# Swapping the stationary and the moving operand of the experts' second product, and dropping the transposes behind it

### Which function is being tuned?

```python
N, D, E, F = (2304, 512, 8, 1024)
...
logits = x @ w_gate
...                       # greedy assignment, at most N // E = 288 tokens per expert
for e in range(E):
    mask = assigned == e
    h = np.maximum(x[mask] @ w1[e], 0.0)
    out[mask] = h @ w2[e]
```

### Which lines change?

The activations of `e_down` are now stationary, 96 tokens by 128 features, and 512 columns of the weight move. A step has 9 matmuls of 512 columns in three banks, where it had 12 of 288 in four. The banks hold rows, which ScalarE copies straight to `o_row` in the stage `out`. The stage `out_rows`, the tile `oT` and the transposes are gone, and GpSimd scatters all three groups of an expert in the stage `out`, at the end of that expert in the plan. An expert has 60 yields in the plan where it had 71 (68 for the first). The constants that pace the side work stay.

```diff
--- before.py
+++ after.py
@@ -208,9 +208,6 @@
         plan.append(("turn_x", k, d, *on_bank(b, "ex_lo", k * DT + d + 1)))
         have.add(("turn", k, d))
 
-    def write_rows(k, g, b):
-        plan.append(("out_rows", k, g, *on_bank(b, "o_row", k * SG + g + 1)))
-
     routing = (None for k in range(E) for _ in route(k))
     loading = load_weights()
 
@@ -227,9 +224,6 @@
     def expert(k):
         for f in range(F2T + 1):
             if f < F2T:
-                if k and 2 <= f < SG + 2:
-                    write_rows(k - 1, f - 2, (f + 1) % 2)
-                    yield
                 ready("split_e", k * PIECES + (1 if f < F2T // 2 else 3), 1)
                 b, before = on_bank(f % 2, "e_lo", k * F2T + f + 1)
                 for part in range(4):
@@ -246,11 +240,11 @@
             if f:
                 f1 = f - 1
                 ready("split_e", k * PIECES + DT + f1 // 2, 1)
-                for o in range(DT):
-                    plan.append(("e_down", k, f1, o))
+                for g in range(SG):
+                    plan.append(("e_down", k, f1, g))
                     yield
-                    if f == F2T and o in (1, 3) and k < E - 1:
-                        turn(k + 1, 2 + o // 2, o // 2)
+                    if f == F2T and g < 2 and k < E - 1:
+                        turn(k + 1, 2 + g, g)
                         yield
         put("out", k)
 
@@ -262,8 +256,6 @@
     for k in range(E):
         for _ in expert(k):
             beside()
-    for g in range(SG):
-        write_rows(E - 1, g, g % 2)
     return plan
 
 
@@ -331,7 +323,6 @@
         xg = sb("xg", [SLOTS, 2, SG, D], f32, top)
         xgT_hi, xgT_lo = (sb("xgT_" + n, [P, DT, CAP], f32r, top) for n in ("hi", "lo"))
         e_hi, e_lo = (sb("e_" + n, [P, 2, CAP], f32r, top) for n in ("hi", "lo"))
-        oT = sb("oT", [P, DT, CAP], f32, top)
         o_row = sb("o_row", [SLOTS, SG, D], f32, top)
         before = sb("before", [P, P], bf16, top)
         place_c = sb("place_c", [P, PLACE_AT[-1]], f32, top)
@@ -402,8 +393,8 @@
         x_turned, ex_hi, ex_lo = (sem(n) for n in ("x_turned", "ex_hi", "ex_lo"))
         ew_hi, ew_lo_dve, ew_lo_pool = (sem(n) for n in ("ew_hi", "ew_lo_dve", "ew_lo_pool"))
         e_up_done, e_hi_done, e_lo_done, e_down_done = (sem(n) for n in ("e_up_done", "e_hi_done", "e_lo_done", "e_down_done"))
-        oT_kept, o_turned, o_kept = (sem(n) for n in ("oT_kept", "o_turned", "o_kept"))
-        bank_freed_by = {"ex_lo": ex_lo, "o_row": o_kept, "e_lo": e_lo_done}
+        o_kept = sem("o_kept")
+        bank_freed_by = {"ex_lo": ex_lo, "e_lo": e_lo_done}
 
         bank_qk = lambda n: bank[n % 2 if n < ALONE else 5]
         bank_s = lambda n: bank[2 + n % 2 if n < ALONE else 6]
@@ -634,14 +625,6 @@
                         done = t.transpose(bank[b][:, g * SLOTS:(g + 1) * SLOTS], xg[:, k % 2, g, d * P:(d + 1) * P],
                                            ident[:SLOTS, :SLOTS])
                     done.then_inc(x_turned, 1)
-                elif stage == "out_rows":
-                    g, b, freed = more
-                    t.wait_ge(bank_freed_by[freed[0]], freed[1])
-                    t.wait_ge(oT_kept, DT * (k + 1))
-                    for o in range(DT):
-                        done = t.transpose(bank[b][:SLOTS, o * P:(o + 1) * P], oT[:, o, g * SLOTS:(g + 1) * SLOTS],
-                                           ident[:, :])
-                    done.then_inc(o_turned, 1)
                 elif stage == "e_up":
                     f, part, freed = more
                     cols = slice(f * P, (f + 1) * P)
@@ -663,19 +646,20 @@
                     if part == 3:
                         done.then_inc(e_up_done, 1)
                 elif stage == "e_down":
-                    f, o = more
+                    f, g = more
                     n = 2 * (k * PIECES + DT + f // 2 + 1)
-                    if o == 0 and f % 2 == 0:
+                    if g == 0 and f % 2 == 0:
                         t.wait_ge(ew_lo_dve, split_on_dve(n))
                         t.wait_ge(ew_lo_pool, n - split_on_dve(n))
                     if f == 0 and k:
-                        t.wait_ge(oT_kept, (k - 1) * DT + o + 1)
+                        t.wait_ge(o_kept, (k - 1) * SG + g + 1)
+                    cols = slice(g * SLOTS, (g + 1) * SLOTS)
                     for m, (w, x) in enumerate(((w2_hi, e_hi), (w2_lo, e_hi), (w2_hi, e_lo))):
-                        if o == 0 and m == 0:
+                        if g == 0 and m == 0:
                             t.wait_ge(e_hi_done, k * F2T + f + 1)
-                        if o == 0 and m == 2:
+                        if g == 0 and m == 2:
                             t.wait_ge(e_lo_done, k * F2T + f + 1)
-                        done = t.matmul(bank[2 + o][:, :CAP], w[:, k % 2, f, o * P:(o + 1) * P], x[:, f % 2, :],
+                        done = t.matmul(bank[2 + g][:SLOTS, :], x[:, f % 2, cols], w[:, k % 2, f, :],
                                         start=f == 0 and m == 0, stop=f == F2T - 1 and m == 2)
                     done.then_inc(e_down_done, 1)
 
@@ -780,7 +764,7 @@
                     if e >= 2 and h == 0 and j < DT:
                         s.wait_ge(e_up_done, (e - 1) * F2T)
                     if e >= 2 and h == 0 and j >= DT:
-                        s.wait_ge(e_down_done, (e - 1) * F2T * DT)
+                        s.wait_ge(e_down_done, (e - 1) * F2T * SG)
                     s.activation(half_of(w1_hi, w2_hi, n, h), ew_stage[:, n % NSTAGE, h * D:(h + 1) * D],
                                  ACT.Copy).then_inc(ew_hi, 1)
                 elif stage == "turn_x":
@@ -789,24 +773,18 @@
                         s.wait_ge(e_up_done, k * F2T)
                     s.wait_ge(x_turned, k * DT + d + 1)
                     s.activation(xgT_hi[:, d, :], bank[b][:, :CAP], ACT.Copy).then_inc(ex_hi, 1)
-                elif stage == "out_rows":
-                    g, b, _ = more
-                    if k:
-                        s.wait_ge(d_scatter[g], 16 * k)
-                    s.wait_ge(o_turned, k * SG + g + 1)
-                    s.activation(o_row[:, g, :], bank[b][:SLOTS, :], ACT.Copy).then_inc(o_kept, 1)
                 elif stage == "relu":
                     n = k * F2T + more[0]
                     if n >= 2:
-                        s.wait_ge(e_down_done, DT * (n - 1))
+                        s.wait_ge(e_down_done, SG * (n - 1))
                     s.wait_ge(e_up_done, n + 1)
                     s.activation(e_hi[:, n % 2, :], bank[n % 2][:, :CAP], ACT.Relu).then_inc(e_hi_done, 1)
                 elif stage == "out":
-                    if k:
-                        s.wait_ge(o_turned, SG * k)
-                    for o in range(DT):
-                        s.wait_ge(e_down_done, ((k + 1) * F2T - 1) * DT + o + 1)
-                        s.activation(oT[:, o, :], bank[2 + o][:, :CAP], ACT.Copy).then_inc(oT_kept, 1)
+                    for g in range(SG):
+                        if k:
+                            s.wait_ge(d_scatter[g], 16 * k)
+                        s.wait_ge(e_down_done, ((k + 1) * F2T - 1) * SG + g + 1)
+                        s.activation(o_row[:, g, :], bank[2 + g][:SLOTS, :], ACT.Copy).then_inc(o_kept, 1)
 
             s.dma_start(ident[:, :], a["c_ident"]).then_inc(d_ident, 16)
             s.dma_start(bias[:, :, :].bitcast(u16), a["c_bias"]).then_inc(d_bias, 16)
@@ -1041,12 +1019,12 @@
                             bounds_check=N - 1).then_inc(d_gather[k % 2], 16)
                 elif stage == "split_e" and (2 * k + more[0]) % 8 != 2:
                     low_part(g, k, more[0], ew_lo_pool)
-                elif stage == "out_rows":
-                    i = more[0]
-                    g.wait_ge(o_kept, k * SG + i + 1)
-                    g.indirect_dma_start(
-                        out=out["out"], out_offset=bass.IndirectOffsetOnAxis(ap=tok_idx[:, k, i:i + 1], axis=0),
-                        in_=o_row[:, i, :], in_offset=None, bounds_check=N - 1).then_inc(d_scatter[i], 16)
+                elif stage == "out":
+                    for i in range(SG):
+                        g.wait_ge(o_kept, k * SG + i + 1)
+                        g.indirect_dma_start(
+                            out=out["out"], out_offset=bass.IndirectOffsetOnAxis(ap=tok_idx[:, k, i:i + 1], axis=0),
+                            in_=o_row[:, i, :], in_offset=None, bounds_check=N - 1).then_inc(d_scatter[i], 16)
 
             g.memset(kD_hi[:, :, :, :].bitcast(f32), 0.0).then_inc(zeroed, 1)
             g.memset(kD_lo[:, :, :, :].bitcast(f32), 0.0).then_inc(zeroed, 1)
```

### Where does the old version spend its time?

The page is one execution under the profiler, slowest core; times in us unless marked ns, Lnnn a source line. Parts: engine busy times, 40 slices in busy tenths (PEclk is TensorE's granted clock), DMA queues, the critical chain, the costliest instruction groups (busy, mean ns, idle before and its releaser), DMA issues.

```text
span 1063.5 us, 18486 instructions
## 1 busy us (share of the span) xinstructions
PE 933.8 (88%) x6432; PEld 826.3 (78%) x6432; DVE 549.7 (52%) x1873; ACT 439.7 (41%) x1300; POOL 389.0 (37%) x454
## 2 busy tenths in 40 slices
PE   4776898999999999898999999933899999999995
PEld 3555687879888888788889899823788888889995
DVE  4887777766665566665532322243345545654320
ACT  4776565554444444553321121212233443433442
POOL 3444343322222222222212212125145667556641
PEclk9787999999999999999999999955988999999998
DMA  5343222111111110110000000032234446354510
GB/s 138 89 109 97 64 68 54 34 32 44 23 27 46 27 27 20 52 27 14 1 30 1 1 30 1 31 109 78 83 100 146 139 125 204 120 165 125 157 63 30
DMA packets 88651, 72.56 MB, mean 68 GB/s; under 512 B 63184, under 2 KB 63344, under 8 KB 88560
## 3 DMA queue, kind: packets, MB, share of 16 engines
q1 hardware_dynamic: 84096, 60.99, 20.3%
q0 software_dynamic: 3072, 9.44, 2.9%
q10 hardware_dynamic: 1392, 0.96, 0.3%
HBM read 61.93 MB, written 9.44 MB: 67 GB/s over the span
## 4 chain that ended last, share of the span: by engine, by line
PE 77%; DVE 9%; ACT 5%; issue 3%; DMA 3%; POOL 2%; SPq 0%; ACTq 0%; POOLq 0%; DVEq 0%
PE bank L533 19%; PE bank L550 19%; PE bank L661 10%; PE bank L678 9%; PE bank L512 4%; PE bank L486 4%; PE bank L593 3%; PE bank L498 3%; POOL w_lo L1003 1%; ACT prob L708 1%; DMA raw_k<-k 1%; PE bank L565 1%; DMA ew_stage<-moe_w 1%; DVE prob L849 1%; DVE hot L978 1%
## 5 line engine op out<-in xcount | busy, mean ns | idle before, releaser
L1030 POOL TENSOR_TENSOR h_lo<-hid,h_hi 128x384 fp32r<-128x384 f32 x96 | 97.0, 1010 | 332.8 <-ACT h_hi L746 332.8
L1003 POOL TENSOR_TENSOR w_lo<-ew_stage,w_hi 128x512 fp32r<-128x512 f32 x112 | 142.0, 1291 | 111.8 <-ACT w_hi L784 111.3
L746 ACT ACTIVATE h_hi<-hid 128x384 fp32r<-128x384 f32 x96 | 50.3, 524 | 217.2 <-PE bank L550 183.9
L895 DVE TENSOR_SCALAR hid<-bank,alpha 128x384 f32<-128x384 f32 x96 | 59.2, 617 | 141.7 <-PE bank L533 140.7
L550 PE MATMUL bank<-wo_hi,h_hi 128*128 128x512 f32 x288 | 116.8, 405 | 0.0
L550 PE MATMUL bank<-wo_lo,h_hi 128*128 128x512 f32 x288 | 114.5, 398 | 0.0
L550 PE MATMUL bank<-wo_hi,h_lo 128*128 128x512 f32 x288 | 114.4, 397 | 0.0
L533 PE MATMUL bank<-x_hi,wi_hi 128*128 128x384 f32 x384 | 88.2, 352 | 14.7 <-ACT x_hi L741 11.8
L863 DVE CUSTOM_DVE_ANT_0 prob<-bank,bias 128x256 f32<-128x256 f32 (+2 forms) x160 | 56.9, 391 | 75.5 <-PE bank L486 71.4
L784 ACT ACTIVATE w_hi<-ew_stage 128x512 fp32r<-128x512 f32 x128 | 76.5, 625 | 44.0 <-DMA ew_stage<-moe_w 43.7
L678 PE MATMUL bank<-e_hi,w_hi 128*128 128x288 f32 x256 | 83.7, 327 | 1.6 <-ACT e_hi L803 1.6
(11 more groups left out here) (137 smaller groups left out, 2159.0 us busy)
## 6 DMA issues: line engine op xcount, KB each, us to landing
ew_stage<-moe_w SPq DMA_DIRECT2D x64, 512.0 KB, 4.1
y_rows<-y_row SPq DMA_DIRECT2D x18, 256.0 KB, 2.1
raw_q<-q SPq DMA_DIRECT2D x64, 64.0 KB, 2.4
raw_k<-k SPq DMA_DIRECT2D x64, 64.0 KB, 2.5
raw_v<-v SPq DMA_DIRECT2D x64, 64.0 KB, 2.0
y_row<-moe_w_in SPq DMA_DIRECT2D x16, 256.0 KB, 3.0
y_row<-moe_w_out SPq DMA_DIRECT2D x16, 256.0 KB, 2.7
bias<-c_bias ACTq DMA_DIRECT2D x1, 768.0 KB, 5.0
```

The source lines that it names most:

```text
L746: s.activation(h_hi[:, n % 2, :], hid[:, n % 2, :], ACT.Copy).then_inc(h_hi_done, 1)
L895: step(v.tensor_scalar(hid[:, k, :], h, 0.0, alpha[:, f:f + 1], ALU.min, ALU.mult))
L1003: eng.tensor_sub(half_of(w1_lo, w2_lo, n, h), ew_stage[:, n % NSTAGE, h * D:(h + 1) * D], half_of(w1_hi, w2_hi, n, h)).then_inc(signal, 1)
L1030: g.tensor_sub(h_lo[:, n % 2, :], hid[:, n % 2, :], h_hi[:, n % 2, :]).then_inc(h_lo_done, 1)
```

### How long did it take before?

| | us |
|---|---|
| median of 3 runs | 1064.99 (1064.14 to 1065.43) |
| the profiled execution, own time | 1065.26 |
| its span in the trace | 1063.5 |
| TensorE matmul busy | 933.8 (88%) |
| VectorE busy | 549.7 (52%) |
| ScalarE busy | 439.7 (41%) |
| GpSimd busy | 389.0 (37%) |
| mean granted TensorE clock | 0.938 |

### Did it help?

Change in run time: +6.8%.

The changed kernel takes 1137.03 us (1136.73 to 1137.88) against 1065.21 us (1064.14 to 1065.61) beside it: ratio 1.0677, 95% interval 1.0659 to 1.0696, 6.8% slower.

A forecast was written before the change was run, and what follows sets the result against it. TensorE was taken to bound the expert stage. 1065 before, +31 columns, -10.5 transposes and about -5 tail (together +16, 1081), then +16 new waits, gave 1097 us, 8 in 10 between 1080 and 1117.

The forecast's parts named there:

- New waits: Expert stage: idle TensorE at up to seven expert boundaries and late gathered rows, 16 us more, partly offset by a present stall.
- late weight halves: Expert boundaries: low halves made just before the next second product needs them, 3 to 5 us idle TensorE at up to seven.
- gathered rows late: At half of the expert boundaries the gathered rows may come late too; no size of its own.
- Second product: Expert stage: 4608 instead of 3456 columns make a step 0.48 us longer, 31 us over 64 steps.
- Transposes: Expert stage: removing 24 groups of four transposes, 0.44 us each, saves 10.5 us.
- tail: Kernel end: oT copies, last transposes and last o_row wait go, first scatter can start earlier; about 5 us back.
- The mere swap: Expert stage: matmul work and tail together, before any new waits, +16 us, 1081 us.
- GpSimd stopped at an expert's end: GpSimd waits for copied rows, spends about 3.7 us on three scatters, then makes three low halves, 1.29 us each.
- The stall at 950 us: A present stall of some 8 us near 950 us may move away, partly offsetting new waits; faster overall 0.03.

### Why the prediction had the direction and not the size

The forecast was 1097 us, 8 in 10 between 1080 and 1117: 1065 before, +31 for the extra columns, -10.5 and -5 for the transposes and the tail, +16 for new waits. Measured were 1137.0.

The main cause of the outcome is not the matmuls but the plan's steps. Routing and weight splits of the next expert advance one step at each yield of the current one. The change took 11 of 71 yields from each expert (8 of 68 from the first), and the routing needs 61 and the weight halves 64. With 11 empty steps put back, and nothing else, the changed kernel takes 1076.6 us and not 1137.0; with 11 steps taken from the kernel before, that takes 1118.1 and not 1065.4. So about 60 of the 72 us are late side work. Moving the scatters back as well brings 4.6 us more, and about 7 us are left for the swap itself.

- **New waits, 16 us forecast: the step that failed.** The forecast named late weight halves and GpSimd's stop at up to seven boundaries between experts, 3 to 5 us each, and gathered rows late at half of them, and put 16 us on all of it. The mechanisms named were right; the term was some 60 us. Seven times 3 to 5 us would by itself have been 21 to 35, and the trace has seven such waits, 27.6 us in all; the late gathers had no price. From 700 us on, TensorE's waits sum to 88.0 us in the changed kernel and 45.2 with the steps put back, +42.8. The idle time before the second product that ends with a low half or is put down to issue makes +25.8 of it (27.6 against 1.8), gathers make +19.7 (31.5 against 11.8), all others -2.7. TensorE's busy time is 337.2 against 317.9 us for the same matmuls, +19.3. Together 62.1; the two spans differ by 62.3.
- **What the sum left out: the clock.** A long wait costs more than its own length, by the slow matmuls behind it. After 6.9 us without work the granted clock was at its lower level, 1.2 GHz, and matmuls of 512 columns started 0.43 us apart; some 4 us later, at 2.4 GHz, they started 0.23 us apart. The mean granted clock from 700 us on was 0.85 in the changed kernel and 0.92 with the steps put back; the 19.3 us of busy time above go with it. The kernel before had such a stretch around 957 us, so its trace had the price. There 18 matmuls of 288 columns took 4.53 us at a granted clock of 0.50, where twelve take 1.60 at its end (chain that ended last of the kernel before: start us, us):

```profile
956.56 4.53 PE bank L661 x18
```

The Trainium skill ("TensorE: Matmul & The Clock Gate", section "What's actually happening") states these two levels, the lower one after idle time; this trace agrees, 0.43 against 0.23 us.

- **Second product, +31 us forecast.** Right. A step takes 2.07 us for 9 x 512 columns against 1.60 for 12 x 288. The trace's busy time of that line is 129.4 us before and 157.0 (+27.7) in the kernel with the steps and the scatters both put back.
- **Transposes, -10.5, and tail, -5.** Four transposes held the chain for 0.44 us, 24 groups give 10.5; no run took them out alone. The tail gave 3.1 us: from the last matmul of the second product to the end of the last scatter's issue it is 4.2 us with both put back, and was 7.3 before.
- **The mere swap, 1081 forecast.** 9 us too high: with steps and scatters put back it took 1072.0. From 700 us on, TensorE's waits sum to 42.6 us there against 47.6 before, the busy time of the first product is 126.7 against 132.1, and between 820 and 1040 us the granted clock was 1.00 against 0.98. The stall at 950 us that might move away did: between 940 and 960 us the clock was 0.87 before and 1.00 in that kernel. Busy times of overlapping matmuls don't add up exactly, so how the 9 us divide stays open.
- **GpSimd stopped at an expert's end.** Right, but the smaller part: moving only the three scatters into the next expert gave 14.8 us while the halves were late, and 4.6 us when they ran ahead. The Trainium skill ("PSUM — Partial Sum Buffer", section "Engine vs sequencer instructions") calls the queues of ScalarE, VectorE and GpSimd strictly first in, first out. The trace agrees: at one boundary the high part that the first of three low halves needs was copied by 906.08 us, yet they started at 909.11, 0.02 us after the end of the third scatter of GpSimd, and TensorE 0.09 us after them.
- **Routing or weight halves?** With the routing cut to 54 steps the time was 1112.2 us: TensorE's waits for gathered rows fell from 31.5 to 9.4 us, those for low halves didn't. With a half every 3 steps and the routing at 61 it was 1188.7. There the waits for gathered rows doubled to 63.8 us, and since each weight load waits for its expert's number and the relus stand behind it in ScalarE's order, those for `e_hi` grew from 2.8 to 16.2. The shortage of the routing is the one that spreads. How the 60 us divide between the two exactly, and what both constants together would do, wasn't tried.

### What carries over to other kernels?

Where side work is advanced by the steps of the main work, removing main work also removes steps: count what each stream needs per round against what is left, before pricing a single instruction. Here 60 against 61 and 64 cost about 60 us, where the swap of the operands itself cost about 7, or 11 with the scatters at each expert's end. When a stream falls behind, add to each wait the slow matmuls behind it, and look first at the stream on which the others depend.

### What did the runs show that was not expected?

One low half on VectorE took 4.84 us beside three on GpSimd; the 16 that VectorE makes have a median of 0.69 (timeline of the changed kernel: start us, us):

```profile
1092.87 4.84 DVE L981 TENSOR_TENSOR w_lo<-ew_stage,w_hi 128x512 fp32r<-128x512 f32 x1 [0.58 <-ACT w_hi L768]
1093.45 3.70 POOL L981 TENSOR_TENSOR w_lo<-ew_stage,w_hi 128x512 fp32r<-128x512 f32 x3
...
1097.25 0.71 PE L662 MATMUL bank<-w_hi,e_hi 128*96 128x512 f32 x1 [5.96 <-issue]
```

It ended 0.56 us after the third one of GpSimd, though it had started first by the trace. TensorE started before it was done, so it didn't wait for this one. Another such half stands in the chain that ended last of the changed kernel (start us, us):

```profile
1032.79 4.51 DVE w_lo L981
...
1037.72 0.74 PE bank L584 x18
```

By the timeline it ran from 1032.74 us for 4.56 us. It too started before three of GpSimd and ended 0.56 us after them. The routing's `reach` came behind it on VectorE, and TensorE stood idle for 1.71 us until `reach` was made. The 16 halves of VectorE took 23.8 us in the changed kernel and 13.6 with the steps put back, where the longest took 1.85. No run varied this alone.
